# Attention, routed experts and feed-forward in one block instead of three, with a drain on GpSimd near the end

**Profiler page.** The page is one execution under the profiler, slowest core; times in us unless marked ns, Lnnn a source line. Parts: engine busy times, 40 slices in busy tenths (PEclk is TensorE's granted clock), DMA queues, the critical chain, the costliest instruction groups (busy, mean ns, idle before and its releaser), DMA issues. The chain is left out here.

```text
span 1190.1 us, 22404 instructions
## 1 busy us (share of the span) xinstructions
PE 1175.2 (99%) x7166; PEld 1060.2 (89%) x7166; DVE 979.3 (82%) x1380; ACT 821.0 (69%) x1574; POOL 569.3 (48%) x636
## 2 busy tenths in 40 slices
PE   9999999999999999999999999999999999999997
PEld 7888888888788998999989989899999999999997
DVE  6999999999789999999999997878534887873353
ACT  6999999999766877877877877555434754433343
POOL 7998888888234667676776672211101010000010
PEclk9999999999999999999999999999999999999999
DMA  2244334322123643773464105443237532203352
GB/s 75 68 131 126 104 97 114 90 72 56 36 61 118 252 160 133 266 264 136 160 244 155 55 23 177 125 142 108 72 102 230 172 103 68 80 27 94 107 173 93
DMA packets 101314, 144.83 MB, mean 122 GB/s; under 512 B 32136, under 2 KB 72840, under 8 KB 101200
## 3 DMA queue, kind: packets, MB, share of 16 engines
q1 hardware_dynamic: 94880, 112.96, 30.8%
q0 software_dynamic: 6160, 30.44, 7.6%
q10 hardware_dynamic: 160, 0.00, 0.0%
HBM read 205.83 MB, written 19.34 MB: 189 GB/s over the span
## 5 line engine op out<-in xcount | busy, mean ns | idle before, releaser
L993 ACT CAST w_hi<-w_raw 128x768 fp32r<-128x768 f32 (+1 forms) x294 | 249.7, 930 | 19.6 <-DMA w_raw<-moe_w_in 12.0
L1227 DVE TENSOR_TENSOR w_lo<-w_raw,w_hi 128x1024 fp32r<-128x1024 f32 x85 | 184.4, 2204 | 1.3 <-ACT w_hi L993 1.3
L807 POOL TENSOR_TENSOR w_lo<-w_raw,w_hi 128x1024 fp32r<-128x1024 f32 x41 | 101.9, 2490 | 100.0 <-ACT w_hi L993 100.0
L1235 DVE TENSOR_TENSOR w_lo<-w_raw,w_hi 128x768 fp32r<-128x768 f32 x127 | 135.8, 1131 | 0.0
L1746 POOL DMA_INDIRECT out_rows<-o_sb,out_index x4 | 4.1, 1015 | 266.2 <-DVE y_sb L2091 203.4
L432 ACT ACTIVATE probs<-ps_s,neg_max 112x448 f32<-112x448 f32 x192 | 123.2, 653 | 0.0
L501 DVE TENSOR_REDUCE neg_max<-ps_s 112x2 f32<-112x896 f32 x96 | 104.1, 1085 | 20.4 <-PE ps_s L300 20.3
L933 PE MATMUL ps_y<-w_hi,hT_hi 128*128 128x384 f32 x336 | 116.9, 348 | 0.0
L507 DVE TENSOR_TENSOR pT_lo<-ps_pt,pT_hi 112x448 fp32r<-112x448 f32 x192 | 113.5, 611 | 2.0 <-ACT pT_hi L441 1.8
L935 PE MATMUL ps_y<-w_hi,hT_lo 128*128 128x384 f32 x336 | 113.3, 337 | 0.0
L934 PE MATMUL ps_y<-w_lo,hT_hi 128*128 128x384 f32 x336 | 113.3, 337 | 0.0
(11 more groups left out here) (385 smaller groups left out, 3431.4 us busy)
## 6 DMA issues: line engine op xcount, KB each, us to landing
w_raw<-moe_w_in SPq DMA_DIRECT2D x80, 1536.0 KB
out_raw<-moe_w_out_in SPq DMA_DIRECT2D x63, 384.0 KB, 3.1
in_raw<-moe_w_in_in SPq DMA_DIRECT2D x16, 384.0 KB
raw_odd<-moe_w_in_in SPq DMA_DIRECT2D x16, 384.0 KB
qk_raw<-q_in SPq DMA_DIRECT2D x48, 112.0 KB, 2.1
qk_raw<-k_in SPq DMA_DIRECT2D x48, 112.0 KB, 2.2
v_raw<-v_in SPq DMA_DIRECT2D x48, 112.0 KB, 2.0
x_rows<-x_tok SPq DMA_DIRECT2D x48, 112.0 KB, 2.6
```

Source lines behind the costliest of these rows:

```text
L807: pool.tensor_tensor(w1_lo[:, c, :], w1_raw[:, c, :], w1_hi[:, c, :].bitcast(F32), ALU.subtract).then_inc(s_w1plo, 1)
L993: act.copy(out[:, c, :], raw[:, c, :]).then_inc(s_hi, 1)
L1227: dve.tensor_tensor(w1_lo[:, c, :], w1_raw[:, c, :], w1_hi[:, c, :].bitcast(F32), ALU.subtract).then_inc(s_w1lo, 1)
L1235: dve.tensor_tensor(w2_lo[:, c, :], w2_raw[:, c, :], w2_hi[:, c, :].bitcast(F32), ALU.subtract).then_inc(s_w2lo, 1)
```

**Old kernel.**

| what | value |
| --- | --- |
| median of three runs | 1191.8 us |
| the profiled execution's own time | 1191.81 us |
| its span | 1190.1 us |
| TensorE matmul busy | 1175.2 us, 99% |
| VectorE busy | 979.3 us, 82% |
| ScalarE busy | 821.0 us, 69% |
| GpSimd busy | 569.3 us, 48% |
| TensorE busy, 0 to 329.30 us | 324.99 us |
| TensorE busy, 329.30 to 345.70 us (routing) | 15.87 of 16.40 us, mostly dummies |
| TensorE busy, 345.70 to 731.00 us | 384.79 of 385.30 us |
| TensorE busy, 731.00 to 1184.00 us | 449.52 of 453.00 us |
| granted TensorE clock, mean | 0.999 |

**Computes.**

```python
q_n, k_n = rmsnorm(q, g_q), rmsnorm(k, g_k)          # (4, 12, 448, 64)
attn = softmax(q_n @ k_n.T / 8)                      # per head
x = (attn @ v).transpose(0, 2, 1, 3).reshape(1792, 768)
logits = norm(x) @ norm(expert_emb).T / tau          # 8 experts
e = argmax(logits); gate = softmax(logits)[e]
y = gate * (relu(x @ w1[e]) @ w2[e])                 # w1 768x1024, w2 1024x768
h = y @ w_in                                         # 768x2048
out = maximum(0.01 * h, h) @ w_out                   # 2048x768
```

**Change tried.** The three functions no longer open a block each. They return their five instruction lists, and `program` calls them in turn inside one block, so no engine waits for all others between stages. Where the end of a block had stood for an order between engines, there is now a wait on a semaphore. The last two operations of VectorE in the experts are swapped, and `in_low` counts up. The fewer dummies are 14 for 15 and 10 for 12. The four whole banks of the hidden product are taken in another order. GpSimd drains ahead of tile 11, the first of the last group of stores.

```diff
@@ attention @@
-        block = ctx.enter_context(nc.Block())
-        @block.sync
-        def _(sp):
+        def on_sync(sp):
...
-            keep_running(pe, 15, ps_tr[:, 0:P], ident)
+            keep_running(pe, 14, ps_tr[:, 0:P], ident)
...
+        return s_lg, (on_sync, on_gpsimd, on_tensor, on_scalar, on_vector)
@@ experts @@
             b = N // R // T - 1
+            sp.wait_ge(s_lg, b + 1)
             sp.dma_start(x_rows.rearrange("(b p t) d -> p t b d", t=T, p=R)[:, :, b, DM:X],
...
-                keep_running(pe, 12, spare, consts["ident"])
+                keep_running(pe, 10, spare, consts["ident"])
                 pe.wait_ge(s_hot, 1)
...
                         act.wait_ge(s_x_out, stored)
+                        act.wait_ge(s_lg, N // R // T)
...
-                dve.tensor_tensor(xT_lo[0][:, :, :], in_raw[0][:, :, :], xT_hi[0][:, :, :].bitcast(F32), ALU.subtract)
+                dve.tensor_tensor(xT_lo[0][:, :, :], in_raw[0][:, :, :], xT_hi[0][:, :, :].bitcast(F32), ALU.subtract).then_inc(s_in0, 1)
...
-            for j in range(3, TILES):
+            for j in range(3, TILES - 1):
                 y_lo(j)
             in_low()
+            y_lo(TILES - 1)
+        return {"products": (s_2, items * C2), "high": s_yhi, "low": s_ylo, "in": s_in0}, (on_sync, on_gpsimd, on_tensor, on_scalar, on_vector)
@@ feed_forward @@
+        def whole_bank(k):
+            return ps[:, (2, 3, 0, 1)[k], 0:Q]
...
+            sp.wait_ge(*experts_done["products"])
             def load_last():
...
             def hidden_product(u):
+                if u == 0:
+                    pe.wait_ge(experts_done["high"], 2 * TILES - 2)
+                    pe.wait_ge(experts_done["low"], TILES)
+                    pe.wait_ge(experts_done["in"], 2)
                 if u == 1:
+                    pe.wait_ge(experts_done["high"], 2 * TILES)
                     pe.wait_ge(s_inhi, 1)
                     pe.wait_ge(s_inlo, 1)
                 for half in range(2):
                     cols = slice(half * Q, (half + 1) * Q)
-                    h = ps[:, 2 * u + half, 0:Q]
+                    h = whole_bank(2 * u + half)
...
             for t in range(J):
+                if t == groups[3][0]:
+                    pool.drain()
                 store(t)
...
             def in_high():
                 act.wait_ge(s_in_in[1], 16)
+                act.wait_ge(*experts_done["products"])
...
             def first_sums(k):
+                if k == 0:
+                    dve.wait_ge(*experts_done["products"])
+                    dve.wait_ge(experts_done["high"], 2 * TILES)
@@ program @@
+        stages = (first_stage, second_stage, third_stage)
+        block = ctx.enter_context(nc.Block())
+        @block.sync
+        def _(sp):
+            for on_sync, _, _, _, _ in stages:
+                on_sync(sp)
```

More of the change, by code:

```diff
@@ L157, in fills, with on_gpsimd @@
             return (n - u) * (per // 2) + per
-        @block.gpsimd
-        def _(pool):
+        def on_gpsimd(pool):
             pool.memset(ident[:, :], 0.0).then_inc(s_made, 1)
@@ L286, in _, with on_tensor @@
                 tables(m)
-        @block.tensor
-        def _(pe):
+        def on_tensor(pe):
             def scores(n, u, g):
@@ L391, in _, with on_scalar @@
             outputs(N - 1, (N - 1) % 2)
-            keep_running(pe, 15, ps_tr[:, 0:P], ident)
-        @block.scalar
-        def _(act):
+            keep_running(pe, 14, ps_tr[:, 0:P], ident)
+        def on_scalar(act):
             def square(n, u):
@@ L474, in _, with on_vector @@
                     exp(m, m % 2, 2)
-        @block.vector
-        def _(dve):
+        def on_vector(dve):
             def sum_squares(n, u):
@@ L626, in constants, with experts @@
     }
-def experts(nc, consts, x_rows, rt, w1, w2, w1_raw, w2_raw, s_first, s_x_out, stored, s_logits_out, y_rows, w_in, in_raw, s_in_in, shared, s_y_out):
+def experts(nc, consts, x_rows, rt, w1, w2, w1_raw, w2_raw, s_first, s_x_out, stored, s_lg, s_logits_out, y_rows, w_in, in_raw, s_in_in, shared, s_y_out):
     E, DM, F = w1.shape
@@ L1331, in _, with feed_forward @@
                 y_lo(j)
-            for j in range(3, TILES):
+            for j in range(3, TILES - 1):
                 y_lo(j)
             in_low()
-def feed_forward(nc, consts, x_rows, y_rows, w_in, w_out, in_raw, s_in_in, shared, s_y_out, stored, out):
+            y_lo(TILES - 1)
+        return {"products": (s_2, items * C2), "high": s_yhi, "low": s_ylo, "in": s_in0}, (on_sync, on_gpsimd, on_tensor, on_scalar, on_vector)
+def feed_forward(nc, consts, x_rows, y_rows, w_in, w_out, in_raw, s_in_in, shared, s_y_out, stored, experts_done, out):
     DM, F = w_in.shape
@@ L1791, in scale_h @@
                     act.wait_ge(s_g, k - 1)
-                act.mul((e5, e4)[k % 2][:, :], ps[:, k, 0:Q], 0.01).then_inc(s_aside, 1)
+                act.mul((e5, e4)[k % 2][:, :], whole_bank(k), 0.01).then_inc(s_aside, 1)
             def first_sums_high(o, k):
@@ L1969, in hidden_whole @@
                 dve.tensor_tensor(g_whole[:, f, :].rearrange("p (j r) -> p j r", r=P)[:, :, r * M:(r + 1) * M],
-                                  ps[:, k, 0:Q].rearrange("p (j r) -> p j r", r=M), (e5, e4)[k % 2][:, :].rearrange("p (j r) -> p j r", r=M),
+                                  whole_bank(k).rearrange("p (j r) -> p j r", r=M), (e5, e4)[k % 2][:, :].rearrange("p (j r) -> p j r", r=M),
                                   ALU.max).then_inc(s_g, 1)
@@ L2168, in _ @@
                         copy_out(g, t)
+        return on_sync, on_gpsimd, on_tensor, on_scalar, on_vector
 def program(nc, q, k, v, g_q, g_k, emb, tau, w1, w2, w_in, w_out, out):
@@ L2210, in program @@
             with nc.sbuf_tensor("x_tok", [R, T, B * H, D + E], F32, side="right") as x_tok:
-                attention(nc, consts, q, k, v, g_q, g_k, emb, tau, w1, w2, x_tok, x_rows, rt, w1_raw, w2_raw, s_first, s_x_out)
+                s_lg, first_stage = attention(nc, consts, q, k, v, g_q, g_k, emb, tau, w1, w2, x_tok, x_rows, rt, w1_raw, w2_raw, s_first, s_x_out)
             def kept(name, shape, dt=F32):
@@ L2225, in program, with _ @@
             }
-            experts(nc, consts, x_rows, rt, w1, w2, w1_raw, w2_raw, s_first, s_x_out, 16 * (B * (H + 1) - 1), s_logits_out, y_rows, w_in, in_raw, s_in_in,
+            experts_done, second_stage = experts(
+                    nc, consts, x_rows, rt, w1, w2, w1_raw, w2_raw, s_first, s_x_out, 16 * (B * (H + 1) - 1), s_lg, s_logits_out, y_rows, w_in, in_raw, s_in_in,
                     shared, s_y_out)
         y_stored = [16 * len(range(u, items, 2)) for u in range(2)]
-        feed_forward(nc, consts, x_rows, y_rows, w_in, w_out, in_raw, s_in_in, shared, s_y_out, y_stored, out)
+        third_stage = feed_forward(nc, consts, x_rows, y_rows, w_in, w_out, in_raw, s_in_in, shared, s_y_out, y_stored, experts_done, out)
+        stages = (first_stage, second_stage, third_stage)
[4 more added lines that the diff above has]
+                on_sync(sp)
+        @block.gpsimd
+        def _(pool):
+            for _, on_gpsimd, _, _, _ in stages:
+                on_gpsimd(pool)
+        @block.tensor
+        def _(pe):
+            for _, _, on_tensor, _, _ in stages:
+                on_tensor(pe)
+        @block.scalar
+        def _(act):
+            for _, _, _, on_scalar, _ in stages:
+                on_scalar(act)
+        @block.vector
+        def _(dve):
+            for _, _, _, _, on_vector in stages:
+                on_vector(dve)
 _INS = ["q", "k", "v", "g_q", "g_k", "moe_expert_emb", "moe_tau", "moe_w1", "moe_w2", "moe2_w_in", "moe2_w_out"]
```

**After the run.** Run time stayed within half a per cent, down by 0.34%.

The kernel took 1187.2 us, the median of six runs (1185.91 to 1187.82), beside 1190.92 us for the kernel before in the runs that go with them. The ratio is 0.9966, with a 95% interval of 0.9954 to 0.9979, so it is faster by 0.34%; the two medians lie 3.7 us apart. The profiled execution took 1187.75 us with a span of 1186.0 us, 4.1 us shorter than the span before.

What follows compares the result with a forecast made beforehand. The prediction took TensorE to bound each stage, busy for 99% of the whole run's span. Seams of 1.0 + 1.6 = 2.6 us, plus perhaps 0.2 us at the end, gave 1189.0 us, between 1187.3 and 1191.2.

Steps and rivals of the forecast that it cites:

- TensorE binds inside each stage: Between 345.7 and 731 us TensorE is busy for 384.79 of 385.30 us, so only block seams and the end can win.
- First seam: Between the last logits addition (ends 328.12 us) and VectorE's routing (329.35): 1.23 us becomes about 0.1 us; 1.0 us won.
- Second seam: Between the last expert product (734.64 us) and the next stage's first (736.59): 1.61 us of TensorE idle, 1.6 us won.
- The drain ahead of the last stores: GpSimd's added drain stands ahead of stores for which GpSimd waits 41.62 us; counted as 0 us.
- a cheaper end: At the kernel's end, one barrier that all engines pass together: perhaps 0.2 us won.
- The way to the other side: Added waits and drain leave gaps near 755 to 760 us, final barrier pays for seams' drains: 1192.5 us; no separate chance.

**Why the prediction was partly right, and where it failed.**

**TensorE binds inside each stage, so only the seams and the end can win: right.** The expert stage took 387.82 us from its first to its last product before, and 388.13 after; the third stage 447.14 and 446.94. The traces of six kernels, the experiments' among them, spread over 387.66 to 388.13 and 446.38 to 447.40 us there, so neither difference is shown to be an effect of the change.

**First seam, 1.0 us won: right that VectorE was held there, a little small.** VectorE's idle time between the logits and the routing fell from 1.23 to 0.04 us, and the first expert product came 1.32 us sooner after the logits. I had taken off 0.1 us for the wait and 0.1 for GpSimd; the wait cost 0.04, and GpSimd's gather followed its index as closely as before (1.20 us from one start to the other, 1.21 before). What I had not seen is who came last to that meeting: TensorE, which ran its 15 dummies until 329.04 us, while VectorE was through at 328.39 and SyncE at 328.90. In one block the dummies, now 14, still run until 329.06, and VectorE doesn't wait for them. Fewer dummies alone could have won at most 0.16 us there, an estimate from SyncE's 328.90.

**Second seam, 1.6 us won: right in size, and half right in what held it.** From the last expert product to the next matmul it is 0.18 us and was 1.95, so 1.77 us are won. Both low parts were in time, as forecast. But I took the seam for the meeting of engines that end their work. In the kernel before GpSimd had ended its work at 732.87 us and was held by its drain until 736.31, while the drains of all others had ended by 735.6. With an extra drain put into an idle stretch of GpSimd in the kernel of three blocks, that seam drain ended at 732.76, and TensorE's idle time fell from 1.61 to 0.94 us. The rest was work and the meeting itself: VectorE's last low part ended at 735.18 us there, and TensorE started at 735.55. How much of the 1.77 us the swap of VectorE's last two operations gives is not shown, as no run has it alone. (VectorE itself gained 1.2 us on TensorE's last product, where I had said 0.85; nothing in the sum hangs on it.)

**The drain ahead of the last stores, 0 us, and 0.2 us for a cheaper end: this step failed.** I read that GpSimd had 41.62 us to spare there, and concluded that a drain in that place does nothing. It does nothing there; it shortens the next one. The end of the kernel waits for GpSimd's last drain, and that drain took 4.77 us in the kernel before and 3.40 us with the added one. From the last matmul to the end, three blocks take 6.4 us without the added drain and 5.1 with it; one block takes 9.2 us without it, 5.1 with it, and 6.3 with the drain moved to where the second seam was. So the drain that I priced at nothing wins the 1.25 us of the end, and the 0.2 us for a cheaper end was not there.

The main cause of the outcome is thus two things that need each other: one block takes the two meetings away, 1.3 and 1.8 us in the traces, and the added drain keeps the end from taking them back. Without it the last drain is 2.8 us longer than before the change, with it 1.4 us shorter. Four kernels show it:

| | no added drain | added drain |
| --- | --- | --- |
| three blocks | 1190.7 us (ratio 1) | 1189.23 us (0.9986) |
| one block | 1190.39 us (0.9996) | 1187.2 us (0.9966) |

(1187.2 us stands beside a median of 1190.92 us of the kernel before, the others beside 1190.7.) One block without the drain wins the same microseconds at the seams and gives them back at the end: the last drain then takes 7.55 us, 4.15 more than with the added drain and 2.79 more than before the change; by the medians the kernel is 3.2 us slower than with it. The added drain alone, with three blocks, shortens the last one by 1.37 us. Moved to the old seam's place, inside one block, it leaves 4.76 us for the last one and 1188.03 us for the kernel.

**The way to the other side, "the final barrier pays for what the seams drained before", to which I gave small weight: half of it is real.** It is what the kernel without the drain does, with 1190.39 us where I had named 1192.5. The drain that I had priced at nothing is what prevents it. The other half, gaps that come back near 755 to 760 us, did not happen: TensorE waits there once, 0.87 us before the change and 0.91 us after.

So I forecast 1189.0 us with 1187.3 as the lower bound, and 1187.2 was measured, 1.8 us below the forecast. Half of that is the starting value: my sum began at 1191.8 us, a median of three runs, and six runs give 1190.92. The other 0.9 us is the gain, 3.7 us where I had 2.8. In the traces, where it is 4.1 us, the end gave 1.25 instead of 0.2, the first seam 1.32 instead of 1.0 and the second 1.77 instead of 1.6; the stretches inside the stages took 0.24 us of it back, within their scatter. That the kernel would be faster by over 0.2% was right.

What a drain on GpSimd does is not settled. Its length grows with the DMAs that GpSimd itself has issued since its last one: at the end of the kernel 3.40 us with 3 behind it, 4.76 with 36 and 7.55 with 77. It doesn't grow with GpSimd's other work: at the first seam, with some 450 operations and no DMA before it, a drain ended 0.07 us after the last operation. Number and bytes grew together in all runs, so it isn't shown which of them counts, and the price isn't one constant: 41 of them with none under way cost 3.44 us beyond the last operation, 0.084 us each; at the end of the kernel it is 0.041 us each from 3 to 36, where a part can hide behind the landing of the last store, and 0.068 us each from 36 to 77. The Trainium skill says in "DMA: Bandwidth & Descriptors", in the section on SWDGE, HWDGE and iDMA, that GpSimd's cores compute the descriptors of such DMAs in software and append them to rings; that a drain goes over what was left there would fit, but no run here shows it.

**What to carry to other kernels.**

Joining blocks pays what the meetings cost, but also joins their drains: look for the last drain of each engine in the trace, and not only at the work. Where GpSimd issues its own DMAs, put a drain of it into a stretch in which it idles anyway, as late as one can be hidden, before the end of the kernel or before any point at which the others wait for it. An instruction in idle time isn't free of effect by that: ask what state it leaves for the next one on the critical path. And a seam is only as long as its last engine: here that was TensorE's dummies at one and GpSimd's drain at the other.

**What the runs showed of the hardware that I had not expected.**

A drain on GpSimd took 0.85 us at the first seam, nearly all of it the operation still running, and up to 10.27 us later (the last stores ahead of it are in these), while the last store had landed some 3 us after its start in each kernel. In the one-block kernel without the added drain the landing had let SyncE through by 1184.6 us, and the drain ended at 1188.64. The data was there 4 us before the kernel could end. The Trainium skill, "DMA: Bandwidth & Descriptors", in its section on the anatomy of one DMA, puts about 2.0 us of fixed cost on each such DMA, most of it the receipt of the write. With its 436 GB/s for the data, a store of 0.39 MB is by that page an estimate of 2.9 us. The 3.0 us from start to landing agree with it; which part of them is the receipt no run here shows. The drain's further microseconds come on top: 0.2 us with 3 DMAs behind it, 1.5 with 36 and 4.3 with 77.
